# Redoing the first half tile of a windowed sum and gated layer

## What was changed

- **Loads.** The generator's rows for the first half tile, the left half of tile 0 and the input weights come in smaller or more contiguous transfers, spread over the three queues (SyncE, ScalarE, GpSimd); the right half of tile 0 comes later.
- **Low weights.** The low part of the input weights is a VectorE subtraction (`split_in`) and no adding DMA; the output weights are handled in two halves where there were four pieces.
- **Windowed sum.** For both half tiles and tile 1, `conv_wide` does the sum over a half tile in 5 operations over several taps where there were 13 over one tap.
- **Unit 0.** TensorE takes six chunk pairs at once and goes through them by x's parts: what has landed first is used for all six, in cleared banks. x is rounded, split and copied in two parts, on different queues.
- **Chunks** are taken alternately from the two halves of the hidden layer, so that weights load in whole rows.
- **TensorE's loop** over 14 tile pairs (two turns of seven) is written out.

```diff
-    CONV_AT_0 = [2, 2, 1, 1, 2, 2, 1, 1, 1, 0, 0, 0, 0, 0, 0, 0]
-    TURN_0, SPLIT_0 = 9, 10
-    NEXT_AT_0 = [0] * 12 + [1, 1, 1, 0]
-    CONV_AT_1 = [1] * 10 + [0] * 6
-    TURN_1, SPLIT_1 = 10, 11
+    WIDE = 5
+    FIRST_STEPS = 4 * WIDE
+    FIRST_CONV_AFTER = {1: (1,), 3: (2,), 7: (3, 4)}
+    FIRST_TURN, FIRST_ROUND, FIRST_SPLIT = 8, 13, 13
...
+    NEXT_WIDE = 3
+    WIDE_AT_1 = [0, 1, 1, 1, 1, 1, 1, 1] + [0] * 8
+    TURN_1, SPLIT_1 = 8, 10
...
-    LOOP_PAIRS = 7
...
+    LOADS = [(0, 1), (1, 2), (2, 4)]
+    LOAD_OF = [0, 1, 2, 2]
+    OUT_HALVES = 2
+    ROUND_OUT_AFTER, SPLIT_OUT_AFTER = 5, 7
+    TOGETHER = 6
+    WARM_PRODUCTS = 20
+    def chunk_of(j):
+        return j % 2 * (CH // 2) + j // 2
...
+        terms = sb("terms", [P, K * TD // 2])
+        wide = terms[:, :].rearrange("p (k d) -> p k d", k=K)
+        term = [terms[:, b * TD:(b + 1) * TD] for b in range(TERMS)]
...
+        HALO_BY_SP = range(1, 5)
+        HALO_BY_POOL = range(5, BATCH_L)
+        X_FIRST = 16 * (1 + len(HALO_BY_SP))
...
-        def load_w_in(queue, n):
-            def chunks_of(rows, parity):
-                return rows.rearrange("k (c two f) -> k c two f", two=2, f=P)[:, n * (PIECE // 2):(n + 1) * (PIECE // 2), parity, :]
-            cols = slice(n * IN_PIECE, (n + 1) * IN_PIECE)
-            for r in range(2):
-                for slot, rows in enumerate((w_in_main[ROW_HALVES[r], :], w_in_main[ROW_HALVES[1 - r], :], w_in_rem_rows)):
-                    queue.dma_start(w_in_raw[ROW_HALVES[r], slot, cols].rearrange("k (c f) -> k c f", f=P),
-                                    chunks_of(rows, r)).then_inc(w_in_loaded[n], 16)
+        def load_halo(queue, lane, loaded):
+            queue.dma_start(x_win[0][lane::BATCH_L, 0:HALO], x_lanes[lane - 1::BATCH_L, RUN_D - HALO:]).then_inc(loaded, 16)
+        def load_w_in(queue, n, r):
+            a, b = LOADS[n]
+            cols = slice(a * IN_PIECE, b * IN_PIECE)
+            of = slice(r * (F // 2) + cols.start, r * (F // 2) + cols.stop)
+            for slot, rows in enumerate((w_in_main[ROW_HALVES[r], of], w_in_main[ROW_HALVES[1 - r], of], w_in_rem_rows[:, of])):
+                queue.dma_start(w_in_raw[ROW_HALVES[r], slot, cols], rows).then_inc(w_in_loaded[n][r], 16)
...
+        def swap_half(queue, x, r, moved):
+            queue.dma_start(x[ROW_HALVES[r], X_SWAPPED, LEFT].bitcast(F32), x[ROW_HALVES[1 - r], X_MAIN, LEFT].bitcast(F32)
+                            ).then_inc(moved, 16)
+        def move_rem(queue, x, r, moved):
+            queue.dma_start(x[ROW_HALVES[r], X_REM_TWICE, LEFT].bitcast(F32), x[r::2, X_REM, LEFT].bitcast(F32)
+                            ).then_inc(moved, 16)
+        def initial_bank(j):
+            p, r = j // 2, j % 2
+            bank = out_a[r] if p in (4, 5) else h_bank[p % TOGETHER // 2 * 2 + r]
+            return bank[:, COL_HALVES[p % 2]]
+        def initial_place(j):
+            return j % G_RING, COL_HALVES[j // G_RING]
...
-            load_gen(0)
+            sp.dma_start(gen[:, 0:FIRST_ITEMS.stop * K], gen_lanes[:, 0:FIRST_ITEMS.stop * K]).then_inc(gen_first_loaded, 16)
             sp.wait_ge(halo_zeroed, 1)
-            for lane in range(1, BATCH_L):
-                sp.dma_start(x_win[0][lane::BATCH_L, 0:HALO], x_lanes[lane - 1::BATCH_L, RUN_D - HALO:]
-                             ).then_inc(x_loaded[0], 16)
-            load_w_in(sp, 1)
+            for lane in HALO_BY_SP:
+                load_halo(sp, lane, x_loaded[0])
+            load_w_in(sp, 1, 0)
+            load_w_in(sp, 2, 0)
+            sp.dma_start(x_win[0][:, HALO + TD // 2:], x_lanes[:, TD // 2:TD]).then_inc(x_right_loaded, 16)
+            sp.wait_ge(first_high_ready, 1)
+            for r in range(2):
+                swap_half(sp, x_high[0], r, first_high_swapped)
+            sp.wait_ge(first_high_ready, 2)
+            for r in range(2):
+                move_rem(sp, x_high[0], r, first_high_rem_moved)
...
         @block.gpsimd
         def _(pool):
             def load_w_out(n):
-                c = slice(n * PIECE, (n + 1) * PIECE)
-                pool.dma_start(w_out_raw[:, c, :].rearrange("p c d -> p (c d)"),
-                               w_out_main[:, c.start * P:c.stop * P]).then_inc(w_out_loaded[n], 16)
-                pool.dma_start(w_out_rem_raw[:, c, :].rearrange("p c d -> p (c d)"),
-                               w_out_rem_cols[:, c.start * REM:c.stop * REM]).then_inc(w_out_loaded[n], 16)
-            def split_in(n):
-                cols = slice(n * IN_PIECE, (n + 1) * IN_PIECE)
-                pool.wait_ge(w_in_rounded, 2 * n + 2)
-                pool.dma_start(w_in_low[:, :, cols].bitcast(F32), w_in_raw[:, :, cols], accum_op=ALU.add
-                               ).then_inc(w_in_split[n], 16)
+                for raw, given in ((w_out_raw, w_out_main), (w_out_rem_raw, w_out_rem_cols)):
+                    pool.dma_start(out_half(raw, n), out_half(given.rearrange("p (c d) -> p c d", c=CH), n)
+                                   ).then_inc(w_out_loaded[n], 16)
             def split_out(n):
-                chunks = slice(n * PIECE, (n + 1) * PIECE)
                 pool.wait_ge(w_out_rounded, 2 * n + 2)
-                pool.dma_start(w_out_low[:, chunks, :].bitcast(F32), w_out_raw[:, chunks, :], accum_op=ALU.add
+                pool.dma_start(out_half(w_out_low, n).bitcast(F32), out_half(w_out_raw, n), accum_op=ALU.add
                                ).then_inc(w_out_split[n], 16)
-            for n in range(PIECES):
+            pool.wait_ge(halo_zeroed, 1)
+            for lane in HALO_BY_POOL:
+                load_halo(pool, lane, halo_by_pool)
+            for n in range(len(LOADS)):
+                load_w_in(pool, n, 1)
+            for n in range(OUT_HALVES):
                 load_w_out(n)
-            split_in(0)
-            split_out(0)
-            split_in(1)
-            split_in(2)
-            split_out(1)
-            split_in(3)
-            split_out(2)
-            split_out(3)
+            pool.wait_ge(first_low_ready, 1)
+            for r in range(2):
+                swap_half(pool, x_low[0], r, first_low_swapped)
+            pool.wait_ge(first_low_ready, 2)
+            for r in range(2):
+                move_rem(pool, x_low[0], r, first_low_rem_moved)
+            for n in range(OUT_HALVES):
+                split_out(n)
...
+            def first_slot(p, slot, low_x, low_w):
+                cols = slice(p * P, (p + 1) * P)
+                x, w = x_low[0] if low_x else x_high[0], w_in_low if low_w else w_in_high
+                last = slot == SLOTS - 1 and low_x
+                for r, rows in enumerate(ROW_HALVES):
+                    done = nc.tensor.matmul(initial_bank(2 * p + r), w[rows, slot, cols], x[rows, X_SLOTS[slot], LEFT],
+                                            start=False, stop=last and p % 2 == 1)
+                    if last:
+                        done.then_inc(h_ready, 1)
+            def clear_banks(banks):
+                for r, rows in enumerate(ROW_HALVES):
+                    nc.tensor.matmul(banks[r][:, :], warm[rows, 0:P], warm[rows, :], start=True, stop=False)
             def unit_0():
-                for p in range(CHUNK_PAIRS):
+                together = range(TOGETHER)
+                pe.wait_ge(first_high_ready, 1)
+                for p in together:
                     if p % 2 == 0:
-                        pe.wait_ge(w_in_split[p // 2], 16)
-                    first_pair(0, p, 0, LEFT, X_MOVES, wait_hidden=p >= 2)
-                    for k in ((0, 1) if p == 3 else (p - 2,) if p > 3 else ()):
-                        if k % 2 == 0:
-                            pe.wait_ge(w_out_split[k // 2], 16)
-                            pe.wait_ge(w_out_rem_split, k // 2 + 1)
-                        second_pair(0, 0, k, LEFT, last_part=False)
+                        pe.wait_ge(w_in_rounded, p // 2 + 1)
+                    first_slot(p, 0, False, False)
+                pe.wait_ge(first_low_ready, 1)
+                for p in together:
+                    first_slot(p, 0, True, False)
+                for p in together:
+                    if p % 2 == 0:
+                        pe.wait_ge(w_in_split, p // 2 + 1)
+                    first_slot(p, 0, False, True)
+                pe.wait_ge(first_high_swapped, 16 * 2)
+                for p in together:
+                    first_slot(p, 1, False, False)
+                    first_slot(p, 1, False, True)
+                pe.wait_ge(first_low_swapped, 16 * 2)
+                for p in together:
+                    first_slot(p, 1, True, False)
+                pe.wait_ge(first_high_rem_moved, 16 * 2)
+                for p in together:
+                    first_slot(p, 2, False, False)
+                    first_slot(p, 2, False, True)
+                    if p == 0:
+                        pe.wait_ge(first_low_rem_moved, 16 * 2)
+                    first_slot(p, 2, True, False)
```

(215 more changed lines are left out.)

112 lines of the change are left out of this document (52 added, 60 removed).

## The computation

```python
w = weight_gen - np.max(weight_gen, axis=-1, keepdims=True)   # [4, 4096, 8, 7]
w = np.exp(w)
w = w / (np.sum(w, axis=-1, keepdims=True) + 1e-09)
x_pad = np.concatenate([np.zeros((B, K - 1, D)), x], axis=1)   # K = 7, D = 192
x_unf = x_pad[:, idx, :].reshape(B, S, K, H, group)
x = np.einsum('bshk,bskhg->bshg', w, x_unf).reshape(B * S, D)  # 16384 x 192
h = x @ w_in                                                   # 192 x 2048
g = h * (1.0 / (1.0 + np.exp(-h)))
out = g @ w_out                                                # 2048 x 192
```

## Baseline

| | |
|---|---|
| time, median of three | 1156.37 us |
| the profiled execution: its time | 1155.09 us |
| the profiled execution: its span | 1153.2 us |
| TensorE matmul busy | 1121.6 us (97%) |
| TensorE weight load busy | 1034.6 us (90%) |
| VectorE busy | 906.0 us (79%) |
| ScalarE busy | 658.3 us (57%) |
| mean granted TensorE clock | 0.993 |

### Profiler output for the unedited kernel

One profiled execution on the slowest core, in us unless ns is written; L12 is line 12 of the kernel. 1 busy time (PEld: TensorE's weight loads), 2 busy tenths in 40 slices (PEclk: granted clock), 3 DMA queues, 4 the chain that ended last, 5 costly groups with the idle time before them and its releaser, 6 DMA issues.

```text
span 1153.2 us, 25354 instructions
## 1 busy us (share of the span) xinstructions
PE 1121.6 (97%) x10058; PEld 1034.6 (90%) x10058; DVE 906.0 (79%) x1326; ACT 658.3 (57%) x1225; POOL 13.3 (1%) x20
## 2 busy tenths in 40 slices
PE   4889999999999999999999999999999999999997
PEld 3879999999999999999988888888888888888886
DVE  4788978878797787888778787787888788788752
ACT  3664656466565664656556565664656565565553
POOL 2100000000000000000000000000000000000000
PEclk9899999999999999999999999999999999999999
DMA  8522221212221212221212221212221212221110
GB/s 209 102 56 78 71 78 39 73 44 64 78 70 52 60 51 64 70 78 50 62 45 64 78 70 51 60 51 64 70 78 49 63 50 57 78 70 35 31 51 14
DMA packets 39098, 74.29 MB, mean 64 GB/s; under 512 B 6256, under 2 KB 14048, under 8 KB 39008
## 3 DMA queue, kind: packets, MB, share of 16 engines
q1 hardware_dynamic: 34992, 67.64, 20.2%
q0 software_dynamic: 2688, 4.20, 1.9%
q10 hardware_dynamic: 1328, 1.05, 0.3%
HBM read 24.10 MB, written 12.58 MB: 32 GB/s over the span
## 4 chain that ended last, share of the span: by engine, by line
PE 94%; DVE 2%; DMA 1%; SPq 1%; ACT 1%; issue 0%; ACTq 0%
PE h_bank L355 15%; PE h_bank L345 15%; PE h_bank L347 15%; PE out_a L372 10%; PE out_a L376 10%; PE out_a L374 10%; PE out_b L385 10%; PE out_b L383 10%; DVE conv L601 1%; DMA x_win<-in_x_lanes 1%; DVE term L596 0%; SPq L226 0%; DMA x_low<-x_low 0%; SPq L228 0%; DVE g_low L623 0%; SPq L254 0%
## 5 line engine op out<-in xcount | busy, mean ns | idle before, releaser
L455 ACT ACTIVATE g_full<-h_bank 128x512 f32<-128x512 f32 (+1 forms) x528 | 311.7, 590 | 436.6 <-PE h_bank L355 436.5
L623 DVE TENSOR_TENSOR g_low<-g_full,g_high 128x512 fp32r<-128x512 f32 (+1 forms) x528 | 353.2, 669 | 220.0 <-ACT g_high L456 219.0
L345 PE MATMUL h_bank<-x_high,w_in_high 64*128 64x512 f32 (+1 forms) x1584 | 326.1, 383 | 7.9 <-DMA x_high<-x_high 4.6
L347 PE MATMUL h_bank<-x_high,w_in_low 64*128 64x512 f32 (+1 forms) x1584 | 325.0, 381 | 0.0
L456 ACT ACTIVATE g_high<-h_bank 128x512 fp32r<-128x512 f32 (+1 forms) x528 | 313.6, 594 | 0.0
L355 PE MATMUL h_bank<-x_low,w_in_high 64*128 64x512 f32 (+1 forms) x1584 | 226.5, 382 | 2.9 <-DMA x_low<-x_low 2.9
L372 PE MATMUL out_a<-g_high,w_out_high 64*128 64x512 f32 (+1 forms) x1056 | 217.1, 381 | 0.0
L385 PE MATMUL out_b<-g_low,w_out_rem 64*128 64x512 f32 (+1 forms) x1056 | 217.0, 380 | 0.0
L374 PE MATMUL out_a<-g_high,w_out_low 64*128 64x512 f32 (+1 forms) x1056 | 217.0, 380 | 0.0
L383 PE MATMUL out_b<-g_high,w_out_rem 64*128 64x512 f32 (+1 forms) x1056 | 217.0, 380 | 0.0
L376 PE MATMUL out_a<-g_low,w_out_high 64*128 64x512 f32 (+1 forms) x1056 | 216.9, 380 | 0.0
(11 more groups left out here) (47 smaller groups left out, 405.4 us busy)
## 6 DMA issues: line engine op xcount, KB each, us to landing
x_win<-in_x_lanes SPq DMA_DIRECT2D x31, 528.0 KB, 3.6
x_high<-x_high SPq DMA_DIRECT2D x124, 128.0 KB, 2.7
x_low<-x_low SPq DMA_DIRECT2D x124, 128.0 KB, 3.1
out_lanes<-rows_out SPq DMA_DIRECT2D x32, 384.0 KB, 2.3
gen<-in_gen_lanes SPq DMA_DIRECT2D x16, 224.0 KB, 3.7
w_in_low<-w_in_raw POOLq DMA_DIRECT2D x4, 384.0 KB, 5.0
w_out_raw<-in_w_out_main POOLq DMA_DIRECT2D x4, 256.0 KB, 5.7
w_out_low<-w_out_raw POOLq DMA_DIRECT2D x4, 256.0 KB, 5.2
```

Of the source, the lines that this page charges most:

```text
L345: nc.tensor.matmul(h[r], w_in_high[rows, slot, cols], xh[rows, x_slot, n], start=slot == 0, stop=False)
L347: nc.tensor.matmul(h[r], w_in_low[rows, slot, cols], xh[rows, x_slot, n], start=False, stop=False)
L455: nc.scalar.activation(g_full[:, c % G_RING, n], h, ACT.Silu)
L623: nc.vector.tensor_tensor(g_low[:, s, n], g_full[:, s, n], g_high[:, s, n].bitcast(F32), ALU.subtract).then_inc(g_low_ready, 1)
```

## A guess before measuring

TensorE bounds the kernel from 110 us; before that the path is x, three times over. The last copy moving from 74.8 to 65 saves about 10 us, giving 1146 us, 8 in 10 between 1140.5 and 1151.5.

## On the chip

The edit saved 1.2% of the run time.

The changed kernel took 1142.16 us (median of four, 1140.95 to 1144.14), the kernel before 1156.2 us beside it: a ratio of 0.9882, 95% interval 0.9861 to 0.9903, 14.0 us less. Of the page of the kernel after: the engines (busy us, share of the span, instructions), and in 40 slices the granted clock and the DMA engines' busy share in tenths.

The account below looks back on a forecast made before the run.

Parts of the forecast that it names:

- Where the time goes: Whole run: from 110 us TensorE bounds it, nothing moves; the gain is what shortens before unit 2's last x copy, 74.8 us.
- the written-out loop: TensorE's loop after 110 us: with so little idle time there, it can give back 1 us at most.
- The size: Last copy of x's low part before unit 2 lands near 65 for 74.8: about 10 us saved, 1146 us.
- The mis-sized term is the first one: First round of x: with fewer issues per queue and fewer bytes ahead, the windowed sum starts near 9 us for 11.77.
- ScalarE freed of weights: Unit 0: without later weight roundings ScalarE goes through 16 chunks faster; second copy wait ends at 43 us for 49.6.
- TensorE by x's parts: Unit 0: TensorE begins some 2 us after the turn; SiLUs still need all copies and low weights, about 25 for 27.
- Wide operations: Windowed sum on VectorE: 13 operations become 5 over as many elements, saving only some 0.5 us.
- The way to the other side: Start: GpSimd-queue weight loads land late, ScalarE's four roundings precede x's, every round slips, 1160 us; slower 0.04.
- strongest rival: The same late-weight-loads case at the start: every round slips, 1160 us; chance of slower 0.04.

## Review

### Why the prediction was right, and where it was short

**The main cause.** The preparation of the weights was taken out of x's way, and x was loaded earlier. The path to the first whole tile is x, three times over (load, windowed sum, turn, round, copy), and TensorE doesn't run freely before the last copy. That copy was used at 74.85 us before and at 63.09 after: 11.8 of the 13.1 us by which the profiled span fell. Undone alone in the changed kernel (1142.2 us), the parts gave back:

| part undone | time, us | more, us |
|---|---|---|
| low input weights by adding DMAs again | 1150.5 | 8.3 |
| first loads as before | 1147.8 | 5.6 |
| weights prepared between the SiLUs of unit 0 | 1145.7 | 3.5 |
| TensorE pair by pair | 1144.6 | 2.4 |
| tile 1's sum later | 1143.7 | 1.5 |
| one tap per operation | 1143.0 | 0.9 |

By the intervals each difference is known to some 3 us: the first two stand clear of that, the third just, the last three do not. The parts add up to more than 14 us, so they overlap: with the adding DMAs and the old loads both put back the kernel took 1152.0 us, 9.9 more and not 13.9. Both delay the same first SiLU, and with the old loads back the adding DMAs no longer met the output weights' loads and took 5.7 us (median) where they took 12.1 with the new loads. The low weights as a VectorE subtraction were the only part tried alone on the kernel before: it fell by 5.2 us (interval 3.4 to 7.2). They are the largest single part.

**Where the time goes (right).** The prediction read the gain at the last copy ahead of the first whole tile and held the rest of the run to be fixed. From that copy to the end it was 1078.4 us before and 1077.0 after, and 1076.8 to 1077.9 in all seven variants of the changed kernel. It gave the written-out loop 1 us at most: the gap at the loop's turn was 1.11 us and is gone. With the low weights changed alone, and the loop as before, there was a gap of 1.31 us at that turn.

**The size (short by 4 us).** It said 10 us saved and 1146; measured were 14.0 us and 1142.16, inside the range. The mis-sized term is the first one: the sum was to start near 9 us and started at 7.00. It kept the sum behind a load, as before; but the halo loads (the few rows that each lane needs of its neighbour) took 3.4 us (median) on SyncE's queue for 5.9, the last of them there was issued at 3.2 us for 5.0, and in this trace the sum had no load left to wait for. Every later figure is about 2 us early: the first SiLU at 22.8 for 25, the second copies at 40.5 for 43, tile 1 turned at 53.8 for 56, the last copy at 63.0 for 65. The stretches between them were thus right to half a microsecond, the first with some luck: early on the chain ran through the last weight load, so a sum from 9 us on would have put off x's rounding by some 1.3 us and not 2 (an estimate: x's main part turned at 15.5 us, against a rounding that began at 14.15). The rest of the 4 us is the loop's gap, left out of the sum, and the medians, which fell 0.9 us more than the two profiled spans.

**ScalarE freed of weights (right, and larger than told).** The prediction said that ScalarE would go through the 16 chunks faster. From the first SiLU to the rounding of the right half it was 14.6 us before and 10.5 after; with one piece of input weights and half the output weights prepared there again, 13.6.

**TensorE by x's parts (about right).** That the SiLUs still wait for all the copies was right: the first product of x came 0.7 us behind the turn, where some 2 was forecast, the first SiLU 9.0 us behind it. So a change that starts TensorE on x 9 us earlier (14.52 us for 23.50) moved the first SiLU by 4.2 us only. With the pairs taken one by one again the kernel took 2.4 us more, and TensorE's granted clock in 20 to 30 us was 0.72 for 1.00.

**Wide operations (right).** Forecast at 0.5 us a half tile, since they handle as many elements: with one tap per operation the first turn began 0.6 us later, and the time rose by 0.9 us, within the spread of the executions.

**The way to the other side.** The prediction's strongest rival was that weight loads land late and ScalarE's roundings hold x. The mechanism is there, at 0.7 us: x's main part was turned by 13.5 us, and its rounding began at 14.15, behind the fourth piece of weights. The last of them had landed at 12.55; with the old loads the last came at 17.7, and the kernel took 5.6 us more.

**Open.** The stretch from the right half's rounding to tile 1's fell by 3.7 us (24.1 to 20.4). Later placement of tile 1's sum gave back 1.7 of it and one tap per operation 0.4; the remaining 1.6 us were not isolated. In how far the low weights' 5.2 us alone are DMA traffic and how far ScalarE's roundings was not told apart either, nor, in the first loads, the share of x's loads from that of the weights'. The order of the chunks, the output weights in halves and the written-out loop were not undone alone.

### What to carry to other kernels

At a start that nothing hides, list what stands between the first load and the first unit of full speed, and take out everything that is there only because it must be done some time: here weight rounding could go into an engine's idle wait, and an adding DMA into 0.87 us of VectorE a piece. Before you price a copy, look at what else the DMA engines are carrying at that moment, on any queue. And where several delays end at the same wait, undoing one part tells its worth among the others only; undo two together before you add them up.

### What the runs showed of the hardware that was not expected

- Four adding DMAs of 384 KB on GpSimd's queue slowed copies on another queue: x's high copies, 64 KB each on SyncE's queue, took 6.0 us to land for 2.8 without them, and those behind the adds on the same queue 11.4 for 3.5. The Trainium skill (DMA: Bandwidth & Descriptors, section "Issuing engines are not separate DMA queues") says that transfers started by different engines run on the same 16 DMA engines and interleave. By that rule another queue is no escape from the adds, and the run agrees with its 6.0 us.
- The same adds took 5.0 us (median) in the kernel before, 12.1 when they were issued right behind 1.5 MB of output-weight loads on the same queue (loads issued from 7.7 us on, adds from 10.7), and 5.7 when those loads were issued from 1.3 to 3.6 us and the adds from 14.1 on.
- The one turn of TensorE's loop between its two rounds of 14 tiles left the engine idle for 1.11 us, waiting for nothing that the profile shows, and for 1.31 us in the kernel before with the low weights changed alone.
- With six chunk pairs at once TensorE's granted clock was 1.00 (2.4 GHz) in 20 to 30 us; the same products pair by pair, with waits of 0.95 and 2.96 us ahead, had 0.72 there, and a pair of them came every 0.21 us for 0.12 for a time. The order alone doesn't settle it: six at once, with one tap per VectorE operation and waits of 0.70 and 0.85 us ahead, had 0.85 there.
